# A spectral kernel's opening: input loads ahead of the first weights, and the weight fold made from sums and differences of halves

## The diff under test

- The input's loads are issued from the start as before, by SyncE. The weights' four pieces (512 KB each, two loads) are now issued by GpSimd as the first transform's chunks end: piece 0 after the first chunk, 1 after the third, 2 after the fifth, 3 after the seventh.
- GpSimd makes for each piece the sum and the difference of the two halves of the input features (`wpm`).
- A fold is now one product, over 128 features, of the sum (even result columns) or of the difference (odd ones). Its result holds a cosine part in half of the partitions and a sine part in the other half, so each eviction is two operations of 64 partitions.
- The folds stand ahead of the chunks with numbers 6 to 13 instead of 2 to 9, and `row128` ahead of chunk 8 instead of 10, in another bank of ACC.
- The constants are half as large and the features reordered to even first, odd second, on the host.

```diff
--- before.py
+++ after.py
@@ -40,7 +40,9 @@
 W3_FROM = 4
 W4_A = 3
 W4_CUTS = (3, 6, 10, 13, 16)
-U_AT = 10
+FOLD_AT = 6
+U_AT = 8
+U_BANK = 3
 U_PARTS = ((B * (K2 - 1), 0), (B, N1))
 FLIP_AT = 8
 
@@ -90,10 +92,12 @@
 
     xr = at("xr", o4, [PT, XS, XC], fp32)
     wn = at("wn", o4 + 16 * KB, [PT, 2, F], fp32)
-    mcw = at("mcw", o4 + 32 * KB, [PT, 2, 2, PT], fp32)
+    mcw = at("mcw", o4 + 32 * KB, [PT, 2, PT], fp32)
     m47 = at("m47", o4 + 36 * KB, [PT, PT], fp32)
 
     o5 = o4 + 44 * KB
+
+    wpm = at("wpm", o5, [PT, 2, F], fp32)
     W3b = at("W3b", o5, [PT, 2, NQ7, 2, PT], f32r)
     stage = at("stage", o5, [PT, 2, NQ7, 2, PT], f32r)
     stage4 = at("stage4", o5, [PT, 4, 2, D], f32r)
@@ -131,6 +135,7 @@
         x_in = [sem(f"x_in{n}") for n in range(XS)]
         cw_in, cf_in, alpha_in = sem("cw_in"), sem("cf_in"), sem("alpha_in")
         wn_in = [sem(f"wn_in{n}") for n in range(4)]
+        wpm_ready = sem("wpm_ready")
         raw_in = [sem("raw_in0"), sem("raw_in1")]
         pool_step = sem("pool_step")
         w1_done, w1h_ready, w1l_ready = sem("w1_done"), sem("w1h_ready"), sem("w1l_ready")
@@ -184,6 +189,13 @@
             o = ((k - 1) * ND + j - 1) * TW
             return y_in[:, o:o + TW]
 
+
+        def fold_parts(i, which):
+            c, odd = i // 2, i % 2
+            p0, d0 = PT // 2 * (which ^ odd), PT // 2 * odd
+            src = ACC[p0:p0 + PT // 2, i % 4, :].rearrange("p (f c) -> p f c", f=4)
+            return src, [W1[d0:d0 + PT // 2, 4 * c:4 * c + 4, 2 * which + part, :] for part in range(2)]
+
         def eo(t, k, parts=1):
             o = t % 2 * EOW + k * TW
             return EO[:, o:o + parts * TW]
@@ -285,17 +297,29 @@
                 ins.then_inc(pool_step, 1)
                 gp.wait_ge(pool_step, step[0])
 
-            gp.dma_start(mcw[:, :, :, :], cw).then_inc(cw_in, 16)
-            for c in range(4):
+            def load_w1(c):
                 sl = slice(c * 512, (c + 1) * 512)
+                gp.wait_ge(f1_done, 2 * (2 * c + 1))
                 gp.dma_start(wn[:, 0, sl], wa[:, sl]).then_inc(wn_in[c], 16)
                 gp.dma_start(wn[:, 1, sl], wb[:, sl]).then_inc(wn_in[c], 16)
+
+            load_w1(0)
+            gp.dma_start(mcw[:, :, :], cw).then_inc(cw_in, 16)
             gp.dma_start(mcf[:, :], cf).then_inc(cf_in, 16)
             gp.dma_start(alpha_sb[:, :], alpha).then_inc(alpha_in, 16)
             for j in range(2):
                 ins = gp.memset(f32(eo(j, 4)), 0.0)
             ins.then_inc(e_zero, 1)
             chain(gp.memset(f32(W1e[:, :]), 0.0))
+            load_w1(1)
+            for c in range(4):
+                if c + 2 < 4:
+                    load_w1(c + 2)
+                gp.wait_ge(wn_in[c], 32)
+                sl = slice(c * 512, (c + 1) * 512)
+                gp.tensor_tensor(wpm[:, 0, sl], wn[:, 0, sl], wn[:, 1, sl], ALU.add).then_inc(wpm_ready, 1)
+                gp.tensor_tensor(wpm[:, 1, sl], wn[:, 0, sl], wn[:, 1, sl], ALU.subtract).then_inc(wpm_ready, 1)
+
             W2_LOADS = NF * D // 512
 
             def load_w2(k):
@@ -306,7 +330,7 @@
             load_w2(1)
 
 
-            gp.wait_ge(w1l_ready, 8)
+            gp.wait_ge(w1l_ready, 16)
             for p, part in ((0, 2), (32, 3), (64, 2)):
                 gp.dma_start(f32(W1e[p:p + 1, :]).rearrange("p (f c) -> p f c", f=NF), f32(W1[0:1, :, part, :])).then_inc(w1e_in, 16)
             gp.wait_ge(w1e_in, 48)
@@ -432,36 +456,33 @@
                     ins.then_inc(f1_done, 1)
 
 
+
             def fold_w1(i):
-                c, which = i // 2, i % 2
-                sl = slice(c * 512, (c + 1) * 512)
-                if which == 0:
-                    pe.wait_ge(wn_in[c], 32)
+                c, odd = i // 2, i % 2
+                pe.wait_ge(wpm_ready, i + 1)
+                if i == 3:
+                    pe.wait_ge(ul_ready, 2)
                 if i >= 4:
-                    pe.wait_ge(w1l_ready, i - 3)
-                o = ACC[:, i % 4, :]
-                mm(o, mcw[:, 0, which, :], wn[:, 0, sl], start=True, stop=False)
-                mm(o, mcw[:, 1, which, :], wn[:, 1, sl], start=False, stop=True).then_inc(w1_done, 1)
+                    pe.wait_ge(w1l_ready, 2 * (i - 3))
+                mm(ACC[:, i % 4, :], mcw[:, odd, :], wpm[:, odd, c * 512:(c + 1) * 512], start=True, stop=True).then_inc(w1_done, 1)
 
 
             def row128():
                 pe.wait_ge(cf_in, 16)
                 pe.wait_ge(t1b_ready, 1)
                 pe.wait_ge(t1a_ready, 1)
-                pe.wait_ge(w1l_ready, 5)
                 two = 2 * B * (K2 - 1)
-                o = ACC[0:two // 2, 0, 0:N1]
+                o = ACC[0:two // 2, U_BANK, 0:N1]
                 mm(o, T1[N1:PT, 0:two:2, 0], m64x[0][:, 0:N1], start=True, stop=False)
                 mm(o, T1[N1:PT, 1:two:2, 0], m64x[1][:, 0:N1], start=False, stop=True)
-                mm(ACC[0:B, 0, N1:2 * N1], T1[N1:PT, two:two + B, 0], m64x[0][:, 0:N1], start=True, stop=True).then_inc(u_done, 1)
+                mm(ACC[0:B, U_BANK, N1:2 * N1], T1[N1:PT, two:two + B, 0], m64x[0][:, 0:N1], start=True, stop=True).then_inc(u_done, 1)
 
             pe.wait_ge(m47_in, 16)
-            flip1(0)
-            flip1(1)
-            pe.wait_ge(cw_in, 16)
-            for c in range(2, NX):
-                if c - 2 < 8:
-                    fold_w1(c - 2)
+            for c in range(NX):
+                if c == FOLD_AT:
+                    pe.wait_ge(cw_in, 16)
+                if 0 <= c - FOLD_AT < 8:
+                    fold_w1(c - FOLD_AT)
                 if c == U_AT:
                     row128()
                 flip1(c)
@@ -633,21 +654,20 @@
                 fn(T1[:, :, c * XD:c * XD + XH], src, ACT.Copy).then_inc(t1a_ready, 1)
 
             def w1_hi(i):
-                c, which = i // 2, i % 2
                 act.wait_ge(w1_done, i + 1)
-                fn(W1[:, 4 * c:4 * c + 4, 2 * which, :], ACC[:, i % 4, :].rearrange("p (f c) -> p f c", f=4), ACT.Copy).then_inc(w1h_ready, 1)
+                for which in range(2):
+                    src, dst = fold_parts(i, which)
+                    fn(dst[0], src, ACT.Copy).then_inc(w1h_ready, 1)
 
             act.wait_ge(warm_zero, 1)
             fn(warm[:, :], warm[:, :], ACT.Exp)
-            t1_copy(0)
-            t1_copy(1)
-            for c in range(2, NX):
-                if c - 2 < 8:
-                    w1_hi(c - 2)
+            for c in range(NX):
+                if 0 <= c - FOLD_AT < 8:
+                    w1_hi(c - FOLD_AT)
                 if c == U_AT:
                     act.wait_ge(u_done, 1)
                     for n, (r, o) in enumerate(U_PARTS):
-                        fn(e_hl[0:r, 0, n, :], ACC[0:r, 0, o:o + N1], ACT.Copy).then_inc(uh_ready, 1)
+                        fn(e_hl[0:r, 0, n, :], ACC[0:r, U_BANK, o:o + N1], ACT.Copy).then_inc(uh_ready, 1)
                 t1_copy(c)
 
             def eo_hi(t):
@@ -776,24 +796,21 @@
                 nc.vector.tensor_copy(T1[:, :, c * XD + XH:(c + 1) * XD], src).then_inc(t1b_ready, 1)
 
             def w1_lo(i):
-                c, which = i // 2, i % 2
-                hi = W1[:, 4 * c:4 * c + 4, 2 * which, :]
-                dve.wait_ge(w1h_ready, i + 1)
-                tt(W1[:, 4 * c:4 * c + 4, 2 * which + 1, :], ACC[:, i % 4, :].rearrange("p (f c) -> p f c", f=4),
-                   f32(hi), ALU.subtract).then_inc(w1l_ready, 1)
+                dve.wait_ge(w1h_ready, 2 * i + 2)
+                for which in range(2):
+                    src, dst = fold_parts(i, which)
+                    tt(dst[1], src, f32(dst[0]), ALU.subtract).then_inc(w1l_ready, 1)
 
             nc.vector.memset(warm[:, :], 0.0).then_inc(warm_zero, 1)
             for j in range(XS):
                 nc.vector.memset(xr[ROWS:PT, j, :], 0.0).then_inc(x_zero, 1)
-            t1_copy(0)
-            t1_copy(1)
-            for c in range(2, NX):
-                if c - 2 < 8:
-                    w1_lo(c - 2)
+            for c in range(NX):
+                if 0 <= c - FOLD_AT < 8:
+                    w1_lo(c - FOLD_AT)
                 if c == U_AT:
                     dve.wait_ge(uh_ready, 2)
                     for n, (r, o) in enumerate(U_PARTS):
-                        tt(e_hl[0:r, 1, n, :], ACC[0:r, 0, o:o + N1], f32(e_hl[0:r, 0, n, :]), ALU.subtract).then_inc(ul_ready, 1)
+                        tt(e_hl[0:r, 1, n, :], ACC[0:r, U_BANK, o:o + N1], f32(e_hl[0:r, 0, n, :]), ALU.subtract).then_inc(ul_ready, 1)
                 t1_copy(c)
 
             def eo_lo(t):
@@ -948,9 +965,11 @@
     of_cos = np.block([[c, -s], [c, s]])
     of_sin = np.block([[-s, -c], [-s, c]])
     cf = np.concatenate([of_cos, of_sin], 1)
-    c, s = cs(np.arange(D), np.arange(PT), D)
-    s[:, 0] = np.where(np.arange(D) % 2, -2.0, 0.0)
-    cw = np.stack([c, s], 1).reshape(ND, PT, 2, PT).transpose(1, 0, 2, 3)
+
+
+    even, odd = cs(np.arange(PT), 2 * np.arange(N1), D), cs(np.arange(PT), 2 * np.arange(N1) + 1, D)
```

(6 more changed lines are left out.)

## The program it belongs to

```python
def _attn_ref(x):                       # x: 2 x 3008 x 256
    X = np.fft.fft(x, axis=1)
    X = np.fft.fft(X, axis=2)
    return X.real.astype(np.float32)

def _moe_ref(x, w_in, w_out):           # 6016 tokens, 256 -> 2048 -> 256
    h = x @ w_in
    g = np.where(h > 0.0, h, np.exp(np.minimum(h, 0.0)) - 1.0)
    return (g @ w_out).astype(np.float32)

def _moe2_ref(x, w_in, w_out, alpha):   # the same sizes, with a slope for each feature
    h = x @ w_in
    g = np.maximum(h, 0.0) + alpha * np.minimum(h, 0.0)
    return (g @ w_out).astype(np.float32)
```

## The kernel as it stood

| | before |
|---|---|
| median of 3 runs | 988.67 us (988.64 to 991.16) |
| the profiled execution's own time | 988.74 us |
| its span in the profile | 986.9 us |
| TensorE (PE) busy | 967.3 us, 98% |
| VectorE (DVE) busy | 779.4 us, 79% |
| ScalarE (ACT) busy | 620.3 us, 63% |
| GpSimd (POOL) busy | 157.1 us, 16% |
| DMA, first 10 us / next 10 us | 222 / 303 GB/s |
| TensorE busy, 50 to 60 us | 6.85 us |

### One profiled run, no edit

How to read it: one execution, slowest core, us unless ns; L and a number is a source line. 1 busy time by engine, 2 the same in 40 slices (tenths; PEclk the granted TensorE clock), 3 DMA queues, 4 the chain that set the end, 5 groups by cost and what they waited for, 6 DMA issues and landing times.

```text
span 986.9 us, 12203 instructions
## 1 busy us (share of the span) xinstructions
PE 967.3 (98%) x4466; PEld 804.3 (81%) x4466; DVE 779.4 (79%) x879; ACT 620.3 (63%) x808; POOL 157.1 (16%) x182
## 2 busy tenths in 40 slices
PE   7979999999999999999999999999999999999997
PEld 6868888888888888887888888888888888888886
DVE  3358887897887997889788788788878878887765
ACT  2357887787787887777755556555555555555453
POOL 3283141131311661017100000000000000000000
PEclk9999999999999999999999999999999999999999
DMA  8420030210211345322310110011011011000101
GB/s 248 136 70 17 1 139 1 92 47 1 97 44 56 105 171 208 165 86 75 107 38 1 43 43 0 1 43 43 1 44 43 0 38 44 1 1 1 43 1 43
DMA packets 10936, 57.69 MB, mean 58 GB/s; under 512 B 1611, under 2 KB 2315, under 8 KB 7293
## 3 DMA queue, kind: packets, MB, share of 16 engines
q1 hardware_dynamic: 6188, 28.44, 8.3%
q0 software_dynamic: 4688, 28.48, 8.0%
HBM read 32.88 MB, written 24.01 MB: 58 GB/s over the span
## 4 chain that ended last, share of the span: by engine, by line
PE 58%; DVE 2%; ACT 1%; issue 1%; DVEq 0%; ACTq 0%
PE ACC L564 9%; PE ACC L565 9%; PE ACC L566 9%; PE PQ L516 8%; PE PQ L518 8%; PE PQ L517 8%; PE ACC L534 2%; PE ACC L539 2%; PE ACC L535 2%; DVE Gl L842 1%; PE PQ L497 0%; PE PQ L499 0%; PE PQ L498 0%; DVE G L819 0%; PE PQ L503 0%
## 5 line engine op out<-in xcount | busy, mean ns | idle before, releaser
L534 PE MATMUL ACC<-Gh,W 128*128 128x512 f32 x372 | 144.7, 389 | 3.8 <-DVE Gl L842 3.8
L535 PE MATMUL ACC<-Gl,W 128*128 128x512 f32 x372 | 143.6, 386 | 0.0
L842 DVE SCALAR_TENSOR_TENSOR Gl<-G,Gh 128x1024 fp32r<-128x1024 f32 (+1 forms) x96 | 120.1, 1251 | 28.0 <-ACT Gh L670 27.5
L844 DVE TENSOR_TENSOR Gl<-G,Gh 128x1024 fp32r<-128x1024 f32 (+1 forms) x96 | 115.2, 1200 | 17.5 <-ACT Gh L672 17.0
L564 PE MATMUL ACC<-Gh,W 128*128 128x512 f32 x324 | 125.4, 387 | 2.1 <-DVE Gl L844 2.1
L672 ACT ACTIVATE Gh<-G 128x1024 fp32r<-128x1024 f32 (+1 forms) x96 | 100.3, 1045 | 39.7 <-DVE G L834 34.7
L565 PE MATMUL ACC<-Gl,W 128*128 128x512 f32 x324 | 125.1, 386 | 0.0
L566 PE MATMUL ACC<-Gh,W 128*128 128x512 f32 x324 | 125.1, 386 | 0.0
L819 DVE SCALAR_TENSOR_TENSOR G<-H,G 128x1024 f32<-128x1024 f32 (+1 forms) x96 | 123.1, 1282 | 0.6 <-ACT G L691 0.6
L834 DVE SCALAR_TENSOR_TENSOR G<-H,G 128x1024 f32<-128x1024 f32 (+1 forms) x96 | 115.5, 1204 | 3.3
L539 PE MATMUL ACC<-Gh,W 128*128 128x512 f32 x372 | 113.4, 386 | 0.0
(11 more groups left out here) (116 smaller groups left out, 1792.9 us busy)
## 6 DMA issues: line engine op xcount, KB each, us to landing
w_scratch<-stage POOLq DMA_DIRECT2D x4, 1792.0 KB, 7.1
xr<-in_x SPq DMA_DIRECT2D x16, 384.0 KB, 4.0
raw<-in_w POOLq DMA_DIRECT2D x24, 256.0 KB, 4.7
W3a<-w_scratch POOLq DMA_DIRECT2D x3, 1792.0 KB, 11.9
y_scratch<-y_st SPq DMA_DIRECT2D x5, 1024.0 KB, 3.9
y_in<-y_scratch SPq DMA_DIRECT2D x5, 1024.0 KB, 4.9
out_y<-y_st SPq DMA_DIRECT2D x5, 1024.0 KB, 3.9
w_scratch<-stage POOLq DMA_DIRECT2D x4, 1024.0 KB, 4.9
```

The lines of the kernel that those rows point to most:

```text
L534: mm(o, W2[:, f, 0, sl], Gh[:, j, c:c + w], start=f == 0, stop=False)
L535: mm(o, W2[:, f, 0, sl], Gl[:, j, c:c + w], start=False, stop=False)
L842: stt(Gl[:, j, 0:n], G[:, j, 0:n], bias, f32(Gh[:, j, 0:n]), ALU.add, ALU.subtract).then_inc(lo_ready, 1)
```

## Timing with the edit

Change in run time: -0.37%.

| | before | after |
|---|---|---|
| median | 989.07 us (987.34 to 992.0, 9 runs) | 986.25 us (984.48 to 987.38, 9 runs) |
| ratio to before, 95% interval | 1 | 0.9963 [0.9949, 0.9977] |
| span of the profiled execution | 986.9 us | 982.7 us |
| TensorE busy | 967.3 us | 959.4 us |
| first product of a fold | 11.27 us | 19.51 us |

The change is faster by 3.7 us by the ratio (2.3 to 5.0), about half of the 7.9 us that were forecast; the medians alone differ by 2.8 us. The time lies above the forecast range (978.5 to 983.8 us). In the two traces `up1` begins 4.67 us earlier and the span is 4.2 us shorter.

A forecast was written before the change was run, and what follows sets the result against it. TensorE was taken to bound the opening: 6.9 us from halved folds plus 3 us from input first, less 1.5 and 0.5 us of waits, gave about 8.4 us; less 0.5 us given back, 980.8 us, range 978.5 to 983.8.

The forecast's parts named there:

- what bounds the opening, and the 6.9 us: Opening: TensorE bounds it, and halving each of eight folds takes 8 x 0.86 = 6.9 us off TensorE.
- another 3 us from loading the input first: Start: first fold begins near 11.3 us because input shares the DMA with weights; input first gives another 3 us.
- six chunks in a row from 4.6 us at 1.78 us each: First transform's start: with input first, six chunks run back to back at 1.78 us from about 4.6 us.
- the waits among the folds: Near the seventh to ninth chunk: 1.5 us of waits for data or sums, plus 0.5 us at the shared accumulator bank.
- the two chains behind the last fold: Before `up1`: second transform to `up1` 6.2 us, ready 49.7 us; edge copies and memset 8.6 us, over near 49.0 us.
- 0.5 us given back behind `up1`: Behind `up1`: 0.5 us taken back because GpSimd's splitting of the next weights overlaps more VectorE work.

## Review

### Why the direction was right and the gain half of the forecast

The main cause of the gain is the halved fold. Eight folds of one product instead of two take 8 x 0.86 = 6.9 us from TensorE, which was busy without a break there: from fold to fold it took 3.50 us before and takes 2.65 us now. With this fold alone, in the old order, the kernel took 983.6 us, 5.7 us under before (4.0 to 7.5). (A fold makes a part of the first layer's weights; a chunk is one of sixteen steps of the first transform; `up1` is the first stage that uses the folded weights.)

The main cause of the shortfall is the new order, which the forecast booked as a gain of about 3 us. With the order alone and the old fold the kernel took 991.89 us, 2.5 us more than before by the ratio (0.8 to 4.1). In its profile 1.14 us of that stood at `up1` and 2.38 us by 99 us; the part behind `up1` came where the granted clock was 0.66 (70 to 75 us, 1.00 before), and whether the order brings this clock about stays open. Point by point:

- **Right: what bounds the opening, and the 6.9 us.** GpSimd's sums and the doubled evictions stayed hidden behind 2.65 us from fold to fold in all but the third and fourth fold. In the old order they did not quite: the halved first fold waited 1.33 us for GpSimd's sum, and `up1` came 5.3 us earlier, not 6.9.
- **Wrong: another 3 us from loading the input first.** The forecast took the first fold's late start (11.27 us) for a wait for data. It was mostly TensorE at half pace. The two chunks before it took 6.23 us: 3.6 us for the first, 1.79 us for the second, and some 0.6 to 0.85 us of waiting. So under 1 us was to be had. When TensorE was kept busy with products of zeros before the first chunk, that chunk took 1.8 us. The Trainium skill, "TensorE: Matmul & The Clock Gate", section "What's actually happening", has the idle state as the throttled one, which activity releases. By that rule the first products run at the lower level; the trace agrees in their pace, though the profile's own clock column shows 1.00 in this stretch.
- **Wrong: six chunks in a row from 4.6 us at 1.78 us each, over by 15.3 us.** They began at 5.21 us, the first took 3.6 us, and the sixth waited 1.5 us for its input; the first fold's product came at 19.51 us. The forecast had seen that six unmixed chunks ask for 216 GB/s, but put the wait behind them. With the weights held back until the fourth chunk was done, that wait was gone: the weights' share of the DMA made it. The DMA had stood nearly empty just before (49 GB/s from 8 to 10 us), since the first piece waits for the slow first chunk. The old order had the DMA full from 2 us on (255 to 287 GB/s up to 10 us), and no chunk behind its first fold waited for input.
- **Near in sum, not in its parts: the waits among the folds.** The forecast allowed 1.5 us for data or sums and 0.5 us at the accumulator bank that the fourth fold shares with `row128`. Of these 2.0 us 1.3 came: 0.3 us before the third fold (GpSimd's sum) and 1.0 us around `row128` and the fourth fold.
- **Right: the two chains behind the last fold.** `up1` followed the second transform by 6.23 us (forecast 6.2). The edge copy and the cleared row were over at 50.3 us, ahead of `up1` at 53.40, and took 6.2 us rather than 8.6 because the copies landed sooner.
- **Too small, and met only by luck: 0.5 us given back behind `up1`.** The two spans seem to show it (4.67 us gained at `up1`, 4.2 us in the span). But ScalarE's ninth `Qs` copy came at 96.44 us before and at 93.89 us after: the lead was 2.55 us there and 2.67 us near the end, so 2.1 us were given back. Another 1.6 us came in at the very end, where this execution of the kernel before ran at a granted clock of 0.66 and the change at 1.00. With the halved fold in the old order the lead was 5.44 us at the same copy: nothing was given back. The forecast's reason, GpSimd's splitting beside VectorE's work, fits what was lost: fifteen operations of VectorE on two operands of 128x1024 in SBUF took 20.2 us before and 22.8 us in the change. With two of GpSimd's splits moved forward they took 20.0 us, but TensorE got a clock of 0.50 from 65 to 70 us, and the kernel took 986.77 us, no better than the change's 986.25. So the reason is borne out by the operations' times and not shown by the kernel's.

The sum of the trace at `up1`: 6.9 us of products, plus 0.85 us of the old wait, less 0.17 us of a later start, less 1.7 us at the sixth chunk, less 1.4 us among the folds, plus 0.2 us that the folds and `row128` had waited before, is 4.7 us; measured 4.67. The forecast had 8.4 us there.

### What to carry to other kernels

Before you credit a new load order with ending a late start, check the pace of the first work against the same work later: the first chunk took twice a later one's time in both orders. Work that stands between pieces of input also gives the loads time; pulling it apart made a stretch that outran the DMA, and the new order cost 2.5 us by itself. When a change has two parts, build each alone: here one held all of the gain and the other hid a loss. And follow a lead through the whole trace before you trust the difference of two spans: here 2.1 us were lost in the middle and 1.6 us came back at the end, where only the granted clock differed.

### What the runs showed of the hardware that was not expected

- The half pace at the start does not show in the clock column. From 6 to 8 us it says 1.00 while the products run at half the later pace. In mid-kernel it does show: after 6.27 us of waiting for a sum, the granted clock was 0.50 (1.2 GHz) from 24 to 27 us, and fold and chunk took 5.24 us (24.33 to 29.57) instead of 2.65.
- Executions of one kernel differ by where that clock is granted. In the change the spans were 982.7 to 982.9 us at a mean clock of 0.998 and 985.3 to 985.6 us at 0.993. That spread, about 2.7 us, is as large as what the order cost, so it takes many runs to see it.
- VectorE's operation on two operands in SBUF, 128x1024, took 1.22 us alone and up to 2.32 us beside GpSimd's. The Trainium skill, "SBUF — State Buffer", section "Who interferes with whom", names an operation of VectorE with both inputs in SBUF as one that contends with GpSimd's reads; the trace agrees:

```profile
71.97 0.62 POOL L340 TENSOR_SCALAR W<-raw 128x512 fp32r<-128x512 f32 x1
...
72.67 2.15 POOL L347 TENSOR_TENSOR W<-raw,W 128x512 fp32r<-128x512 f32 x1
73.58 2.32 DVE L836 SCALAR_TENSOR_TENSOR G<-H,G 128x1024 f32<-128x1024 f32 x1
...
78.37 1.22 DVE L836 SCALAR_TENSOR_TENSOR G<-H,G 128x1024 f32<-128x1024 f32 x1
```
